# VectorE's routing steps placed in other turns of the second network

## The diff under test

Four moves in program order, all within the body per expert, with the same operations before and after. `update` (three small operations) goes from turn 11 to turn 10, behind the `split` there. `choose` goes from turn 12 to turn 11. The first `cut` of the next search goes with it from turn 14, which it shared with a `split`, to turn 13, which has no other. The last round's `count` on TensorE and `find_full` on VectorE go from turn 1 to turn 2; `find_any` and `narrow` stay in turn 3.

```diff
-LOCATE_AT, NAME_AT, GATHER_AT, CHOOSE_AT, XT_AT = 4, 9, 9, 12, 16
+LOCATE_AT, NAME_AT, GATHER_AT, CHOOSE_AT, XT_AT = 4, 9, 9, 11, 16
 SPLIT_AT = (8, 10, 12, 14)
...
-                    if g == 1:
+                    if g == 2:
                         find_full(e, ROUNDS - 1)
                     if g == 3:
                         narrow(e, ROUNDS - 1)
...
                     if g == NAME_AT:
                         take_ids(e)
-                    if g == NAME_AT + 2:
-                        update(e)
                     if g == CHOOSE_AT:
                         choose(e + 1)
                     if g == CHOOSE_AT + 2:
                         cut(e + 1, 0)
                     if g in SPLIT_AT:
                         split(e, SPLIT_AT.index(g))
+                    if g == CHOOSE_AT - 1:
+                        update(e)
...
-                    if more and g == 1:
+                    if more and g == 2:
                         count(e, ROUNDS - 1)
                     if more and g == 3:
                         find_any(e, ROUNDS - 1)
```

## The program it belongs to

```python
def _moe_ref(x, w_gate, w1, w2):
    cap = N // E                                   # 384
    logits = x @ w_gate
    order = np.argsort(-logits.flatten())
    for idx in order:
        tok, e = (int(idx) // E, int(idx) % E)
        if assigned[tok] >= 0 or counts[e] >= cap:
            continue
        assigned[tok] = e
        counts[e] += 1
    for e in range(E):
        mask = assigned == e
        h = np.maximum(x[mask] @ w1[e], 0.0)       # 384 -> 1024
        out[mask] = h @ w2[e]                      # 1024 -> 384

def _moe2_ref(x, w_in, w_out):
    h = x @ w_in                                   # 384 -> 2048
    relu6 = np.clip(h + 3.0, 0.0, 6.0)
    g = h * relu6 / 6.0
    return g @ w_out                               # 2048 -> 384
```

## Where the time went without the edit

| what | value |
|---|---|
| time, median of 3 (lowest, highest) | 863.32 us (861.49, 863.53) |
| profiled execution: its own time, its span | 862.7 us, 861.0 us |
| PE busy in the span | 797.3 us, 93% |
| DVE busy | 607.9 us, 71% |
| ACT busy, POOL busy | 360.4 us (42%), 282.9 us (33%) |
| one expert with its share of the second network | 82.5 us, PE busy 81.0 us in it |
| PE clock granted in the expert loop | 1.00 |
| PE idle ahead of the first product of turn 2, for a gate of DVE | 0.15 us |

### Profiler output for the unedited kernel

The page is one execution under the profiler, slowest core; times in us unless marked ns, Lnnn a source line. Parts: engine busy times, 40 slices in busy tenths (PEclk is TensorE's granted clock), DMA queues, the critical chain, the costliest instruction groups (busy, mean ns, idle before and its releaser), DMA issues.

```text
span 861.0 us, 17333 instructions
## 1 busy us (share of the span) xinstructions
PE 797.3 (93%) x6242; PEld 755.9 (88%) x6242; DVE 607.9 (71%) x1125; ACT 360.4 (42%) x783; POOL 282.9 (33%) x305
## 2 busy tenths in 40 slices
PE   5999998238999999999999999999999999999997
PEld 4999987137989899999999999999999989999997
DVE  7999998787597558765876687678667775873211
ACT  4888886013434333523442344234423433343332
POOL 4344441011555213412441254026303621352133
PEclk9999999559999999999999999999999999999999
DMA  7576671033212101300220022012201310131000
GB/s 298 193 241 230 228 239 57 10 114 129 77 52 101 52 0 55 119 27 0 76 98 27 9 92 97 4 49 76 76 0 49 98 55 0 49 100 53 1 1 28
DMA packets 22407, 70.15 MB, mean 81 GB/s; under 512 B 2912, under 2 KB 9312, under 8 KB 22368
## 3 DMA queue, kind: packets, MB, share of 16 engines
q1 hardware_dynamic: 19296, 60.18, 20.5%
q0 software_dynamic: 3072, 9.44, 3.2%
HBM read 60.17 MB, written 9.44 MB: 81 GB/s over the span
## 4 chain that ended last, share of the span: by engine, by line
issue 42%; POOL 18%; PE 12%; DVE 8%; ACT 1%; POOLq 1%; DMA 0%; DVEq 0%; ACTq 0%
POOL act_lo L735 13%; PE ps L1090 11%; POOL out L749 2%; POOL rows L700 2%; DVE at_q L848 1%; DVE at_q L937 1%; DVE w_lo L956 1%; DVE gate L1008 1%; ACT gate L798 0%; DMA raw<-in_w 0%; PE ps L1050 0%; POOLq L734 0%; DVE cuts L845 0%; DVE room L896 0%; DVE slot_add L909 0%
## 5 line engine op out<-in xcount | busy, mean ns | idle before, releaser
L735 POOL TENSOR_TENSOR act_lo<-gate,act_hi 128x384 fp32r<-128x384 f32 x128 | 148.1, 1157 | 368.5 <-ACT act_hi L802 368.3
L802 ACT ACTIVATE act_hi<-gate 128x384 fp32r<-128x384 f32 x128 | 67.3, 525 | 184.8 <-DVE gate L1008 180.6
L1090 PE MATMUL ps<-w_out_hi,act_hi 128*128 128x384 f32 x384 | 131.5, 342 | 9.7 <-POOL act_lo L735 9.7
L1090 PE MATMUL ps<-yT_hi,w_in_hi 128*128 128x384 f32 x384 | 133.7, 348 | 2.1 <-DVE gate L1008 1.1
L1008 DVE SCALAR_TENSOR_TENSOR gate<-gate,ps 128x384 f32<-128x384 f32 x128 | 70.5, 550 | 86.5 <-ACT gate L798 83.8
L1090 PE MATMUL ps<-yT_hi,w_in_lo 128*128 128x384 f32 x384 | 130.0, 339 | 0.0
L1090 PE MATMUL ps<-yT_lo,w_in_hi 128*128 128x384 f32 x384 | 129.5, 337 | 0.0
L1090 PE MATMUL ps<-w_out_hi,act_lo 128*128 128x384 f32 x384 | 129.0, 336 | 0.0
L1090 PE MATMUL ps<-w_out_lo,act_hi 128*128 128x384 f32 x384 | 128.6, 335 | 0.0
L798 ACT ACTIVATE gate<-ps,three 128x384 f32<-128x384 f32 x128 | 73.2, 572 | 65.0 <-PE ps L1090 64.3
L786 ACT ACTIVATE act_hi<-ps 128x384 fp32r<-128x384 f32 x64 | 31.5, 492 | 145.0 <-PE ps L1090 145.0
(11 more groups left out here) (182 smaller groups left out, 1588.1 us busy)
## 6 DMA issues: line engine op xcount, KB each, us to landing
raw<-in_w SPq DMA_DIRECT2D x48, 512.0 KB, 3.4
attn_wrk<-in_wrk SPq DMA_DIRECT2D x24, 770.5 KB, 4.7
attn_v<-in_v SPq DMA_DIRECT2D x24, 192.0 KB, 4.7
x_rows<-attn_x SPq DMA_DIRECT2D x24, 192.0 KB, 1.9
raw<-in_w_in SPq DMA_DIRECT2D x6, 512.0 KB, 5.8
raw<-in_w_out SPq DMA_DIRECT2D x6, 512.0 KB, 3.8
rows<-x_rows,gather_ids POOLq DMA_INDIRECT x24, 3.1
out<-rows,scatter_ids POOLq DMA_INDIRECT x24, 2.6
```

What stands on the lines that cost most here:

```text
L735: pool.tensor_tensor(act[1][:, (H1 + g) % 3, :], gate[:, g % 2, :], act[0][:, (H1 + g) % 3, :].bitcast(F32), ALU.subtract).then_inc(g_lo, 1)
L802: act_.activation(act[0][:, (H1 + g) % 3, :], gate[:, g % 2, :], ACT.Copy).then_inc(act_hi, 1)
L1090: last = pe.matmul(out_, w, d, start=start and n == 0, stop=stop and n == len(passes) - 1)
```

## Expected

TensorE was taken to bound the expert loop, each expert's end set by turn 15's gate, act_hi, act_lo chain. 7 x (1.7 + 0.3) = 14 us gave 877 us, 1.6% slower, range 868 to 884.

## Timing with the edit

New time over old: 1.0126, so slower.

The changed kernel takes 874.0 us (873.52 to 874.75) against 863.42 us for the kernel before, ratio 1.0126, 95% interval 1.0111 to 1.0141: slower by 1.3%. The profiled executions had spans of 861.0 and 873.0 us.

A forecast was written before the change was run, and what follows sets the result against it.

The forecast's parts named there:

- The chain that ends an expert: Turn 15: VectorE gate, ScalarE act_hi, GpSimd act_lo set an expert's end; delaying gate 15 lengthens seven experts.
- The delay of gate 15: VectorE, turns 10 to 15: gate 15 starts near 529.0 instead of about 527.3, 1.7 us late in each expert.
- The update ahead of gate 11: VectorE, turn 10: update stands before gate 11 and takes 0.65 us, so gate 11 starts at 514.9.
- the split's wait in turns 12 and 14: VectorE: a split directly behind its gate idles 1.62 us for ScalarE's w_hi, formerly hidden behind choose and the cut.
- The term that was mis-sized: choose on VectorE, now behind gate 11: still 3.6 us, expected to meet GpSimd's act_lo again.
- The cut kept its length: The cut on VectorE, now behind gate 13: still 2.9 us, expected to meet GpSimd's act_lo again.
- some tenths for gates 12 and 13: TensorE also waits some tenths of a us for gates 12 and 13, inside the delay of gate 15.
- The count: TensorE, turn 2: twelve small products no longer fill the wait for gate 0 and add about 0.3 us net.
- The strongest way to not slower: choose and cut run undisturbed by GpSimd, 1.8 us less an expert, about 864 us; same 0.04, faster 0.03.
- The sum of 14 us: Whole kernel: seven experts times 1.7 us for gate 15 plus 0.3 us for the count, nothing removed.

## Review

### Why the prediction was right in direction and a little high

**The cause.** The change is slower because it moves work out of places in which it hid a wait. Of the 1.72 us that an expert takes longer, 0.96 come from choose and the cut, which no longer stand between a gate and a split, 0.69 from update, which no longer stands in an idle of VectorE, and 0.36 from the count, which no longer stands in a wait of TensorE; 0.3 are won back, as choose itself runs quicker.

The largest part works as follows. In each turn VectorE makes a gate. A split, VectorE's low part of a weight slice, needs the high part that ScalarE makes after the gate of the same turn. With nothing between gate and split VectorE stands 1.62 us; with choose (3.3 to 3.6 us) or the cut (2.9 us) between, it doesn't. A turn without a split has an idle of its own of only 1.14 us, while ScalarE makes the next relu. So moving work from the first kind of turn to the second opens 1.62 us and fills 1.14: 0.48 us lost, with the same work done. With the cut alone moved, the kernel took 0.52 us more an expert, 866.83 us in all. Gate to gate, us, in one expert:

| from gate | before | changed | changed, the two splits put beside choose and the cut |
|---|---|---|---|
| 10 to 11 | 4.86 | 5.55 | 5.54 |
| 11 to 12 | 1.68 | 3.81 | 4.97 |
| 12 to 13 | 5.25 | 3.32 | 1.69 |
| 13 to 14 | 1.69 | 3.38 | 4.53 |
| 14 to 15 | 4.52 | 3.30 | 1.68 |
| sum | 18.00 | 19.36 | 18.41 |

The changed kernel has its gates more evenly spread, but the sum counts, since TensorE's last product of an expert waits for GpSimd's act_lo of turn 15, two steps behind gate 15. With the two splits put beside choose and the cut, the changed kernel fell from 874.0 to 867.03 us, 0.90 of the 1.72 us an expert, which shows that the splits' waits were the largest part. TensorE then waits 1.04 us for gate 12 and only 0.2 us at the end of the expert.

**The chain that ends an expert.** The prediction read TensorE's one wait an expert, for act_lo of turn 15, as the place where a late gate 15 shows, and took nothing to absorb it. That was right: gate 15 came 1.36 us later relative to gate 10, the count added 0.36 us, and an expert became 1.72 us longer; seven of them are the 12.0 us between the profiled spans.

**The delay of gate 15.** It was put at 1.7 us and measured 1.36. The update ahead of gate 11 was taken at 0.65 and cost 0.69 us, and the split's wait in turns 12 and 14 came at 1.62 us each, as forecast. The term that was mis-sized is choose, VectorE's seven operations that pick each row's next expert: it was carried over at 3.6 us, on the ground that it would meet GpSimd's act_lo just as before, and took 3.34. It did meet it, but its slowest operation took 1.06 us where it had taken 1.35. The cut kept its length (2.9 us), as forecast. With these terms the delay adds up: 0.69 for update, twice 0.48 for the splits, less 0.3 for choose. The prediction also had TensorE wait some tenths for gates 12 and 13. It lost one or two tenths for gate 12; the larger early waits were for act_lo of turns 13 and 14, about 0.4 us each from start to start, inside the sum all the same.

**update.** Moved alone, its three small operations, which had stood in an idle of turn 11, pushed everything behind: +0.8 us an expert, and 1.5 to 1.6 us more in those in which TensorE's granted clock fell to 0.50 after a wait of 1.76 us (873.08 us in all). The prediction did not weigh a fall of the clock; that none came was luck: the changed kernel, with a longest wait of 1.4 us, kept a granted clock of 1.00 in the expert loop. Together with the early choose its place matters less, because gate 12 then follows choose on either side: with only update put back into turn 11 the changed kernel took 872.03 us, 0.38 us an expert less, which is what choose wins there against act_lo. So the parts measured alone (0.36 for the count, 1.02 for choose and cut, 0.8 for update) come to 2.2 us and not to the 1.72 of the whole.

**The count.** The twelve small products on TensorE were put at 0.3 us in their new place and measured 0.36 (865.26 us with the count and its find_full alone moved). In turn 1 it ran while TensorE had to wait for gate 0 anyway.

**The strongest way to not slower** was that choose and the cut would both run free of GpSimd, 1.8 us less. Choose won 0.3 us, the cut nothing.

The sum of 14 us was thus 2 us above the 12.0 us that the traces show, nearly all of it from choose. The medians differ by 10.6 us; executions of one kernel spread over 1 to 2 us here.

### What to carry to other kernels

Work between an instruction and one that needs another engine's answer to it is free up to that engine's delay; before moving it, compare the wait that it hides where it stands with the idle that it would fill. Lay a long operation into the turn with the longer wait, even if the turns then look uneven, and judge by the time to the last link of the chain. Small operations are judged in the same way: three of 0.2 us each were free in one place and cost their full length one instruction earlier.

### What the runs showed of the hardware

- VectorE and GpSimd slow each other operation by operation. VectorE's step over 128x192 with two inputs took 0.36 us free and 0.67, 1.06 or 1.35 us where GpSimd's act_lo ran, and the same list of seven operations took 3.51, 3.22 or 2.84 us from first start to last end, by which of them was met. GpSimd's act_lo took 1.20 us where it began just behind the start of such a step (521.59 us in the changed kernel) and 1.01 us in the turn after. The reductions, with one input, took 0.35 us each time, also wholly inside act_lo: with choose and the cut alone moved, one runs from 517.40 to 517.75 us and act_lo from 517.12 to 518.24. The Trainium skill, page SBUF — State Buffer, section "SBUF: two separate sides", says that the two engines share a pair of ports that is locked for a whole instruction, and that VectorE wants it for an operation with two inputs in SBUF. The traces agree: in the changed kernel act_lo runs from 521.59 to 522.79 us, and the step begun at 521.96 ends at 523.02, 0.23 us behind act_lo, so most of its own 0.36 us fits behind it. The recorded starts alone don't tell which of the two has to wait: in the kernel before, the step is recorded 0.09 us ahead of act_lo and is stretched all the same.

```profile
517.47 1.35 DVE L837 TENSOR_TENSOR open_logits<-open_logits,rank 128x192 f32<-128x192 f32 x1
```

```profile
517.56 1.03 POOL L735 TENSOR_TENSOR act_lo<-gate,act_hi 128x384 fp32r<-128x384 f32 x1
```

- TensorE's granted clock can fall for a stretch after a short wait: with update alone moved, after a wait of 1.76 us, it was at 1.2 GHz for about 3 us in three of five experts, at 1.5 to 1.6 us each. In the changed kernel, where no wait is over 1.4 us, and in the other runs, with longest waits of 1.1 to 1.5 us, it stayed at 2.4 GHz all through the expert loop. Which of the waits of 1.8 us bring the fall is open.
